# Block attention into routed experts: routing steps interleaved on VectorE, TensorE's small matmuls moved

## What was changed

On VectorE place, choose and run_experts become one function, routing, that issues their operations in turn and waits for each result just before it is needed. On TensorE route(t-3) goes from behind keys_values(t) to behind scores(t), and transpose_pick(t-2) to behind rows_and_logits(t-1). On GpSimd the last two of five low halves go behind the last low_late, ahead of the last four scatters.

```diff
--- before.py
+++ after.py
@@ -539,11 +539,13 @@
                 if t == TILES - 2:
                     low_late(TILES - 4)
                     low_late(TILES - 3)
-                if half >= 0:
+                if 0 <= half < 3:
                     split_lo_half(half // 2, half % 2)
             pool.wait_ge(slot_hot_ok, 1)
             low_late(TILES - 2)
             low_late(TILES - 1)
+            for half in range(3, 5):
+                split_lo_half(half // 2, half % 2)
             for t in range(TILES - LATE, TILES):
                 scatter(t)
 
@@ -932,44 +934,69 @@
                 nc.vector.tensor_reduce(logit[:, t, :], ps_x[:, :, P:P + E + 1].rearrange("p d e -> p e d"), AX_X,
                                         ALU.add).then_inc(logit_ok, 1)
 
-            def choose(t):
-
-                q = t % 2
-                dve.wait_ge(logit_ok, t + 1)
-                nc.vector.max(top_v[:, q, :], logit[:, t, 0:E])
-                link(nc.vector.tensor_scalar(fresh[:, q, :], logit[:, t, E:E + 1], fresh_below[:, 0:1], None, ALU.is_lt))
-                if t == B - 1:
-                    nc.vector.memset(fresh_below[0:1, :], FRESH_BELOW)
-                link(nc.vector.max_index(top_i[:, q, :], top_v[:, q, :], logit[:, t, 0:E]))
-                link(nc.vector.tensor_copy(top_f[:, q, :], top_i[:, q, 0:1]))
-                if t >= 2:
-                    dve.wait_ge(pickT_ok, t - 1)
-                nc.vector.tensor_scalar(pick[:, q, 0:E], iota8_ps, top_f[:, q, :], fresh[:, q, :],
-                                        ALU.is_equal, ALU.mult)
-                nc.vector.tensor_scalar(pick[:, q, Q:Q + E], ones8_ps, fresh[:, q, :], None,
-                                        ALU.is_gt).then_inc(pick_ok, 1)
-
-            def run_experts(t):
-
-                q = t % 2
-                dve.wait_ge(pickT_ok, t + 1)
-                if t >= 2:
-                    dve.wait_ge(route_ok, t - 1)
-                link(nc.vector.tensor_copy(hold[:, q, :], ps_pick[Q:Q + E, 0:P]))
-                link(nc.vector.tensor_tensor_scan(member[:, q, :], hold[:, q, :], ps_pick[0:E, 0:P],
-                                                  member_f[:, q, P - 1:P] if t >= B else 0.0, ALU.mult, ALU.add))
-                link(nc.vector.tensor_tensor_scan(rank[:, q, :], ones_ps, member_f[:, q, :],
-                                                  rank[:, 1 - q, P - 1:P] if t else 0.0, ALU.mult, ALU.add))
-                nc.vector.tensor_tensor(rank_own[:, q, :], rank[:, q, :], member_f[:, q, :], ALU.mult).then_inc(rank_ok, 1)
-
-            def place(t):
-
-                q = t % 2
-                dve.wait_ge(route_ok, t + 1)
-                link(nc.vector.tensor_scalar(far[:, q, :], ps_route[:, E + 1:E + 2], float(CAP), FAR, ALU.is_gt, ALU.mult))
-                nc.vector.tensor_copy(route_tok[:, t, :], ps_route[:, 0:E + 2])
-                link(nc.vector.tensor_scalar(slot_f[:, t:t + 1], ps_route[:, E:E + 1], far[:, q, :], None, ALU.add))
-                nc.vector.tensor_copy(slot_u[:, t:t + 1], slot_f[:, t:t + 1]).then_inc(slot_ok, 1)
+            def mark(ins):
+
+                steps[0] += 1
+                ins.then_inc(dve_step, 1)
+                return steps[0]
+
+            def routing(placed, run, chosen):
+
+                place, experts, choose = placed is not None, run is not None, chosen is not None
+                if experts:
+                    r = run % 2
+                    dve.wait_ge(pickT_ok, run + 1)
+                    if run >= 2:
+                        dve.wait_ge(route_ok, run - 1)
+                    held = mark(nc.vector.tensor_copy(hold[:, r, :], ps_pick[Q:Q + E, 0:P]))
+                if choose:
+                    q = chosen % 2
+                    dve.wait_ge(logit_ok, chosen + 1)
+                    nc.vector.max(top_v[:, q, :], logit[:, chosen, 0:E])
+                    topped = mark(nc.vector.tensor_scalar(fresh[:, q, :], logit[:, chosen, E:E + 1], fresh_below[:, 0:1],
+                                                          None, ALU.is_lt))
+                if place:
+                    p = placed % 2
+                    dve.wait_ge(route_ok, placed + 1)
+                    fared = mark(nc.vector.tensor_scalar(far[:, p, :], ps_route[:, E + 1:E + 2], float(CAP), FAR,
+                                                         ALU.is_gt, ALU.mult))
+                    nc.vector.tensor_copy(route_tok[:, placed, :], ps_route[:, 0:E + 2])
+                if experts:
+                    dve.wait_ge(dve_step, held)
+                    joined = mark(nc.vector.tensor_tensor_scan(member[:, r, :], hold[:, r, :], ps_pick[0:E, 0:P],
+                                                               member_f[:, r, P - 1:P] if run >= B else 0.0,
+                                                               ALU.mult, ALU.add))
+                if choose:
+                    dve.wait_ge(dve_step, topped)
+                    if chosen == B - 1:
+                        nc.vector.memset(fresh_below[0:1, :], FRESH_BELOW)
+                    found = mark(nc.vector.max_index(top_i[:, q, :], top_v[:, q, :], logit[:, chosen, 0:E]))
+                if place:
+                    dve.wait_ge(dve_step, fared)
+                    slotted = mark(nc.vector.tensor_scalar(slot_f[:, placed:placed + 1], ps_route[:, E:E + 1], far[:, p, :],
+                                                           None, ALU.add))
+                if experts:
+                    dve.wait_ge(dve_step, joined)
+                    ranked = mark(nc.vector.tensor_tensor_scan(rank[:, r, :], ones_ps, member_f[:, r, :],
+                                                               rank[:, 1 - r, P - 1:P] if run else 0.0, ALU.mult, ALU.add))
+                if choose:
+                    dve.wait_ge(dve_step, found)
+                    indexed = mark(nc.vector.tensor_copy(top_f[:, q, :], top_i[:, q, 0:1]))
+                if place:
+                    dve.wait_ge(dve_step, slotted)
+                    nc.vector.tensor_copy(slot_u[:, placed:placed + 1], slot_f[:, placed:placed + 1]).then_inc(slot_ok, 1)
+                if experts:
+                    dve.wait_ge(dve_step, ranked)
+                    nc.vector.tensor_tensor(rank_own[:, r, :], rank[:, r, :], member_f[:, r, :],
+                                            ALU.mult).then_inc(rank_ok, 1)
+                if choose:
+                    dve.wait_ge(dve_step, indexed)
+                    if chosen >= 2:
+                        dve.wait_ge(pickT_ok, chosen - 1)
+                    nc.vector.tensor_scalar(pick[:, q, 0:E], iota8_ps, top_f[:, q, :], fresh[:, q, :],
+                                            ALU.is_equal, ALU.mult)
+                    nc.vector.tensor_scalar(pick[:, q, Q:Q + E], ones8_ps, fresh[:, q, :], None,
+                                            ALU.is_gt).then_inc(pick_ok, 1)
 
             def place_late():
 
@@ -1015,19 +1042,13 @@
                     sum_logits(t - 1)
                 if t < KEPT:
                     add_state(t)
-                if 3 <= t < TILES - LATE + 3:
-                    place(t - 3)
-                if t >= 1:
-                    choose(t - 1)
-                if t >= 2:
-                    run_experts(t - 2)
+                routing(t - 3 if 3 <= t < TILES - LATE + 3 else None, t - 2 if t >= 2 else None, t - 1 if t >= 1 else None)
 
             hot_slots(TILES - 4)
             sum_logits(TILES - 1)
-            choose(TILES - 1)
-            run_experts(TILES - 2)
+            routing(None, TILES - 2, TILES - 1)
             hot_slots(TILES - 3)
-            run_experts(TILES - 1)
+            routing(None, TILES - 1, None)
             hot_slots(TILES - 2)
             hot_slots(TILES - 1)
 
@@ -1385,18 +1406,18 @@
             pe.wait_ge(ident_ok, 2)
             for t in range(TILES):
                 scores(t)
+                if t >= 3:
+                    route(t - 3)
                 if t < B:
                     warm(2, ps_route)
                 if t >= 1:
                     rows_and_logits(t - 1)
+                if t >= 2:
+                    transpose_pick(t - 2)
                 if t >= B:
                     between(t)
                 if t < KEPT:
                     keys_values(t)
-                if t >= 3:
-                    route(t - 3)
-                if t >= 2:
-                    transpose_pick(t - 2)
                 within(t)
 
             warm(3, bank[0])
```

## The program it belongs to

```python
# attention, block by block (block = 64)
intra = np.einsum('bhic,bhjc->bhij', qb, kb) * Dmask[None]
intra = np.einsum('bhij,bhjd->bhid', intra, vb)
inter = np.einsum('bhid,bhde->bhie', qb * lam_pow[None], kv_state)
out[:, :, sl] = intra + inter
kv_state = lam_block * kv_state + np.einsum('bhsd,bhse->bhde', kb_dec, vb)
...
# experts, token by token
fresh_e = int(np.argmax(logits[b, s]))
if s == 0 or local_gate[b, s] < 0.5:
    e = fresh_e
else:
    e = prev_e if prev_e >= 0 else fresh_e
h = np.maximum(x[b, s] @ w1[e], 0.0)
out[b, s] = p[e] * (h @ w2[e])
...
# last stage
gate = 1.0 / (1.0 + np.exp(-gate_pre))     # gate_pre: convolution of 5 taps
return (gate * (x @ w_val) @ w_out)
```

## The kernel as it stood

| what | value |
|---|---|
| time, median of 3 runs | 347.16 us (346.83 to 347.31) |
| profiled execution, span | 345.0 us |
| TensorE busy | 337.2 us (98%) |
| VectorE busy | 236.2 us (68%), in the attention stage 4.5 of each 5 us |
| granted TensorE clock, 0 to 120 us | 1.00 |
| chain that ended last | PE 85%, DVE 8%, ACT 2%, DMA 2%, issue 2% |

### Profiler output for the unedited kernel

How to read it: one execution, slowest core, us unless ns; L and a number is a source line. 1 busy time by engine, 2 the same in 40 slices (tenths; PEclk the granted TensorE clock), 3 DMA queues, 4 the chain that set the end, 5 groups by cost and what they waited for, 6 DMA issues and landing times.

```text
span 345.0 us, 6786 instructions
## 1 busy us (share of the span) xinstructions
PE 337.2 (98%) x2558; PEld 304.9 (88%) x2558; DVE 236.2 (68%) x513; ACT 177.2 (51%) x300; POOL 68.9 (20%) x66
## 2 busy tenths in 40 slices
PE   8999999979999999999999999999999999999996
PEld 7888888869989889899899898998999898889986
DVE  5779999986974826818629357277183799999910
ACT  2334555514734635628346357274473887577422
POOL 3634899944000000000000000000220650000000
DMA  7999999343894593693764936937321450100112
GB/s 192 417 410 405 403 404 399 139 170 124 279 339 175 161 345 121 262 330 124 252 234 125 349 138 235 345 113 259 108 63 48 139 155 30 61 32 30 65 61 91
DMA packets 31148, 70.15 MB, mean 203 GB/s; under 512 B 2704, under 2 KB 3216, under 8 KB 30608
## 3 DMA queue, kind: packets, MB, share of 16 engines
q1 hardware_dynamic: 26192, 59.25, 47.4%
q0 software_dynamic: 1920, 6.29, 5.5%
q10 hardware_dynamic: 3008, 4.22, 3.3%
HBM read 55.08 MB, written 14.68 MB: 202 GB/s over the span
## 4 chain that ended last, share of the span: by engine, by line
PE 85%; DVE 8%; ACT 2%; DMA 2%; issue 2%; POOL 0%; SPq 0%; DVEq 0%; ACTq 0%; POOLq 0%
PE bank L1274 81%; DMA qkv_sb<-qkv 2%; DVE w_raw L1205 2%; PE bank L1431 2%; ACT w_raw L771 1%; DVE scores_sb L914 1%; DVE w_sp L1169 1%; DVE bank L961 1%; DVE member_rank L959 1%; ACT w_raw L773 1%; PE bank L1344 1%; DVE w_raw L1220 0%; DVE hold L958 0%; PE bank L1477 0%; DVE x_all L1177 0%
## 5 line engine op out<-in xcount | busy, mean ns | idle before, releaser
L1274 PE MATMUL bank<-w_sp,h_sp 128*128 128x512 f32 (+1 forms) x480 | 106.8, 381 | 0.1
L1274 PEld LDWEIGHTS bank<-w_sp,h_sp 128*128 128x128 f32 x480 | 86.4, 188 | 16.8 <-DVE w_raw L1220 0.3
L1274 PE MATMUL bank<-x_sp,w_sp 128*128 128x256 f32 x768 | 93.6, 283 | 0.0
L1274 PEld LDWEIGHTS bank<-x_sp,w_sp 128*128 128x128 f32 x768 | 93.1, 192 | 0.5
L1004 DVE TENSOR_TENSOR w_sp<-w_raw,w_sp 128x1024 fp32r<-128x1024 f32 x63 | 74.4, 1221 | 11.8 <-ACT w_sp L631 11.5
L631 ACT ACTIVATE w_sp<-w_raw 128x1024 fp32r<-128x1024 f32 x68 | 68.5, 1056 | 13.6 <-PE bank L1274 13.6
L1084 DVE SCALAR_TENSOR_TENSOR h_sp<-bank,h_sp 128x512 fp32r<-128x512 f32 x32 | 22.0, 689 | 57.4 <-ACT h_sp L670 57.4
L670 ACT ACTIVATE h_sp<-bank 128x512 fp32r<-128x512 f32 x32 | 19.1, 598 | 46.5 <-PE bank L1274 46.5
L574 POOL DMA_INDIRECT x_all<-y_slots,early_u x3 | 3.8, 1277 | 165.2 <-DMA y_slots<-y_out 164.6
L1274 PE MATMUL bank<-w_sp 128*128 128x384 f32 x192 | 35.5, 338 | 0.5 <-ACT w_sp L757 0.5
L1274 PEld LDWEIGHTS bank<-w_sp 128*128 128x128 f32 x192 | 33.5, 188 | 2.0 <-DVE w_sp L1169 0.8
(11 more groups left out here) (147 smaller groups left out, 381.5 us busy)
## 6 DMA issues: line engine op xcount, KB each, us to landing
w_raw<-w SPq DMA_DIRECT2D x32, 1024.0 KB, 5.7
qkv_sb<-qkv SPq DMA_DIRECT2D x22, 512.0 KB, 12.4
x_slots<-zeros SPq DMA_DIRECT2D x4, 1024.0 KB, 15.0
x_in<-x_slots SPq DMA_DIRECT2D x7, 512.0 KB, 6.8
y_slots<-y_out ACTq DMA_DIRECT2D x7, 512.0 KB, 5.5
out<-x_in SPq DMA_DIRECT2D x11, 256.0 KB, 2.0
w_raw<-w_val SPq DMA_DIRECT2D x1, 1024.0 KB, 5.2
w_raw<-w_out SPq DMA_DIRECT2D x1, 1024.0 KB, 6.3
```

The lines of the kernel that those rows point to most:

```text
L1274: return nc.tensor.matmul(o, lhsT, rhs, start=start, stop=stop, skip_group_check=free)
```

## A guess before measuring

The prediction took a loop from TensorE through VectorE back to route to bound attention's middle: +3.1 us there and -1.9 us in the tail gave 348.4 us, between 345.4 and 351.0; faster 0.28, same 0.1, slower 0.62.

## On the chip

Change in run time: +1.4%.

The changed kernel takes 352.0 us in the median (351.23 to 354.48, 4 runs) against 347.24 us before, a ratio of 1.0145 with a 95% interval of 1.0119 to 1.017: slower by 4.8 us. The profiled execution is the longest of the four, 354.48 us with a span of 352.6 us; its mean granted TensorE clock is 0.99, that of the two shortest is 1.00, and theirs are the spans 349.4 and 349.5 us.

A forecast was written before the change was run, and what follows sets the result against it.

The forecast's parts named there:

- A loop of TensorE's matmuls, add_state and routing: Middle of attention: rows to keys_values, add_state, routing, route and pick take 5.75 us a tile against 5.31.
- TensorE's part: In the attention loop: rows to the end of keys_values 2.77 us, route plus pick 0.42 us.
- the rank comes 2.17 us after routing begins: VectorE's routing in attention: rank_ok estimated 2.1 us after routing begins, the experts' four steps alone taking 1.62 us.
- the step between add_state and routing: On VectorE in the attention loop: about 0.34 us, after add_state's 0.1 us start.
- the 3.1 us that were put down: Attention: TensorE waits about 0.4 us at route in eight tiles, t from 3 to 10, +3.1 us.
- Only the rank was counted as route's release: TensorE's route in attention: the loop's sum had it wait for rank_ok, 2.1 us of routing plus 0.06 us for the semaphore.
- The tail, from the last add_state to the last rank: End of attention, counted from the end of the last keys_values to the last rank: 16.9 us instead of 18.7, -1.9 us.
- The two splits (low halves of weights) moved on GpSimd have slack: GpSimd, late attention: the two moved weight splits were said to have slack; no time was put down for them.
- The interleaving itself: VectorE's place, choose and experts in attention: about 3.4 us a tile in sequence, estimated 2.4 us to the last pick.

## Afterwards

### Why the prediction named the right side and missed the size

The prediction said 348.4 us, slower, with at most 351.0; measured were 352.0. **The main cause of the loss is that route(t-3) now stands directly behind scores(t).** It needs the rank and the slot that VectorE makes only after add_state, which waits for keys_values of the tile before. With route alone put back behind keys_values, and everything else of the change kept, the kernel took 347.43 us, 0.9988 times the kernel before (0.9961 to 1.0015).

- *A loop of TensorE's matmuls, add_state and routing sets the period: right, and somewhat too short.* The prediction put the period at 5.75 us a tile (its terms as given add up to 5.79); measured were 5.88 (5.31 before). TensorE's part was taken as 3.19 us and is 3.16; the rank comes 2.17 us after routing begins, 2.1 was estimated. Mis-sized most was the step between add_state and routing: routing's first operation waited for add_state's end, 0.46 us after its start, not 0.34. Up to the last add_state the attention stage loses 4.06 us instead of the 3.1 that were put down: seven tiles with a wait lie ahead of it, the first loses 0.37 us and the six others about 0.57 each, and 0.30 us were lost before the first of these waits. Two runs bear the loop out in size: with TensorE's order alone on the old VectorE code, where the rank comes last, the period is 7.02 us (7.0 worked out); with VectorE's choose taken out from between the steps of the ranks it is 5.52 (5.4 worked out).
- *Only the rank was counted as route's release: incomplete.* route also waits for the slot of the tile before. In the changed kernel the slot is done about 0.3 us ahead of the rank (45.30 and 45.62 us), so it does not show. With the four steps of the ranks moved ahead of everything else in routing, the slot came 2.52 us after routing began and the period rose to 6.29 us.
- *The tail, from the last add_state to the last rank, gets 1.9 us shorter: half right.* It went from 18.60 to 17.67 us, 0.93 us less. Of the missing 1.0 us, 0.80 is a wait that the sum left out: TensorE waits for the load of the first expert's rows, which cannot leave before the last scatter has landed, and the last pick stands behind that load (67.69 to 74.94 us from scatter to use).
- *The two splits (low halves of weights) moved on GpSimd have slack, so nothing was put down for them: wrong, and the largest of the three misses.* They have slack as work, but they run from 76.00 to 80.72 us, while VectorE makes slot_hot, the matrices that TensorE's late rows, its last matmuls ahead of the first expert, wait for. The first of the last two took 2.53 us instead of 0.36, and the late rows began 2.62 us after the last rank instead of 0.84, 1.78 us more. With these two splits on VectorE instead, no slot_hot took over 0.54 us, the clock stayed at 1.00 and the late rows started 2.1 us earlier, but the kernel took 352.24 us, since TensorE then waited 2.18 us for the second expert's rows. With the two splits put back at their old place the kernel took 350.64 us, 1.0082 times the kernel before, which is inside the predicted range.
- *The clock was not in the sum.* In the profiled execution of the changed kernel the granted clock was 0.52 in the six microseconds from 80 us on, which cost 1.85 and 0.82 us more; the mean clocks of the four executions (1.00 to 0.99) go with their times (351.2 to 354.5 us).

The sum: predicted were 3.1 - 1.9 = +1.2 us; the profiled execution has 4.06 - 0.93 + 1.78 = +4.9 us without the clock. The two executions with a mean clock of 1.00, of which there is no profile, have spans 4.4 and 4.5 us above that of the kernel before, so some 0.5 us of this sum is not explained. That the medians differ by 4.8 us, nearly the same as the sum, is chance: in one of the two executions around the median the clock had fallen too.

The Trainium skill states in "SBUF — State Buffer", section "Who interferes with whom", that VectorE in a two-port mode, which tensor_scalar can enter, and GpSimd exclude each other for whole instructions. The trace agrees in part: slot_hot, a tensor_scalar, began at 78.34 us, just as GpSimd went from its first split to its second (at about 78.4 us), and ended at 80.87, just after the second (80.72). So it stood back for an operation that began no earlier than itself. With the two splits put back, one slot_hot waited for more than one GpSimd operation in a row, from 71.44 to 74.32 us.

The interleaving itself works: routing, from its first operation to its last, went from 3.4 to 2.6 us with the same operations, and TensorE's own work from 5.31 to 5.12 us a tile. Neither bought anything in the middle of attention, as the loop does not pass through the last pick, and TensorE waits 0.76 us for the 0.19 it saved. The Trainium skill says in "VectorE: DVE Perf Modes", section "The DRAIN you can't avoid", that leaving semaphores out of a chain of operations does not spare the wait between them, and that a next operation that is not held starts earlier. The trace agrees with the second: a 0.15 us operation is followed by an independent one after 0.08 us, and by one that has to wait for its result only after its end.

What stays open is why the clock falls in some executions of a kernel and not in others: executions of the kernel before with a clock of 0.995 or 0.99 occurred as well, and so did one with the two splits put back (0.99).

### What to carry to other kernels

Before a consumer is moved forward, write down everything that it waits for, and follow each to where the producer's engine makes it, in that engine's program order: the sum around that loop is the new period, whatever either engine saves. Interleaving dependent chains shortened the whole here (3.4 to 2.6 us) and delayed the single chain in it (the rank from 1.62 to 2.17 us), so the results that another engine waits for (here two, the rank and the slot) should go first together, with only as much between their steps as is needed or hides. Work on GpSimd is not free for being off the path: look at what VectorE does at the time to which it is moved.

### What the runs showed of the hardware

- A slot_hot (128x256, one source, from SBUF to SBUF) took 0.35 us alone and up to 2.88 us when GpSimd worked beside it. In three runs the long one ended some 0.15 us behind the end of a GpSimd operation (80.87 and 80.72 us in the changed kernel, 77.35 and 77.20 with route put back, 74.32 and 74.16 with the splits put back). The scans of 8x128 that ran under the same GpSimd splits (77.01 and 77.51 us) kept their 0.47 and 0.48 us.
- Short waits of TensorE cost more than themselves when they add up: with 1.9 us of waiting in each 7.0 us tile the granted clock was 0.72 from 68 to 74 us, and two tiles took 8.6 us; with 0.76 us in each 5.88 it stayed at 1.00.
